# Operands of token blocks 2 to 4 made piece by piece around their first use, in a two-layer mixture of experts

**Trace summary.** The page is one execution under the profiler, slowest core; times in us unless marked ns, Lnnn a source line. Parts: engine busy times, 40 slices in busy tenths (PEclk is TensorE's granted clock), DMA queues, the critical chain, the costliest instruction groups (busy, mean ns, idle before and its releaser), DMA issues. The chain is left out here.

```text
span 1245.4 us, 23478 instructions
## 1 busy us (share of the span) xinstructions
PE 1166.1 (94%) x8563; PEld 1120.7 (90%) x8564; DVE 725.7 (58%) x1170; ACT 548.4 (44%) x1140; POOL 553.4 (44%) x644
## 2 busy tenths in 40 slices
PE   7899579999999864999999999989799999999999
PEld 7788569998999764999999999989799999999998
DVE  8998644443344268555555555585755656556554
ACT  5677425454445343443444444454434434434431
POOL 4476213354322127455455445373653653653610
PEclk9999889999999967999999999999899999999999
DMA  7786412443342131010010010112110010010002
GB/s 245 275 262 229 160 61 90 149 159 122 121 163 89 36 124 45 26 51 27 26 52 26 26 51 27 46 58 71 64 52 27 26 52 27 26 51 26 27 1 76
DMA packets 54844, 101.85 MB, mean 82 GB/s; under 512 B 7696, under 2 KB 33296, under 8 KB 54752
## 3 DMA queue, kind: packets, MB, share of 16 engines
q1 hardware_dynamic: 47776, 85.07, 20.9%
q0 software_dynamic: 3520, 10.82, 2.6%
q10 hardware_dynamic: 3456, 4.72, 1.0%
HBM read 85.85 MB, written 14.75 MB: 81 GB/s over the span
## 5 line engine op out<-in xcount | busy, mean ns | idle before, releaser
L999 PE MATMUL bank<-x_hi,a_hi 128*128 128x256 f32 x960 | 277.1, 289 | 31.0 <-DVE r_third L1970 13.9
L1001 PE MATMUL bank<-x_hi,a_lo 128*128 128x256 f32 x960 | 275.1, 287 | 0.0
L1000 PE MATMUL bank<-x_lo,a_hi 128*128 128x256 f32 x960 | 275.0, 286 | 0.0
L999 PE MATMUL bank<-quad_hi,act_hi 128*128 128x384 f32 x768 | 257.9, 336 | 0.0
L1000 PE MATMUL bank<-quad_lo,act_hi 128*128 128x384 f32 x768 | 257.4, 335 | 0.0
L1001 PE MATMUL bank<-quad_hi,act_lo 128*128 128x384 f32 x768 | 257.2, 335 | 0.0
L999 PEld LDWEIGHTS bank<-x_hi,a_hi 128*128 128x128 f32 x960 | 186.6, 194 | 33.6 <-DVE r_third L1970 14.2
L714 POOL TENSOR_TENSOR a_lo<-a_sums,a_hi 128x256 fp32r<-128x256 f32 x176 | 132.0, 765 | 158.3 <-ACT a_hi L1327 157.3
L1911 DVE SCALAR_TENSOR_TENSOR acc<-bank,pw,acc 128x384 f32<-128x384 f32 x168 | 103.5, 616 | 157.9 <-PE bank L1001 157.9
L1001 PEld LDWEIGHTS bank<-x_hi,a_lo 128*128 128x128 f32 x960 | 187.3, 195 | 0.0
L1000 PEld LDWEIGHTS bank<-x_lo,a_hi 128*128 128x128 f32 x960 | 187.0, 195 | 0.0
(11 more groups left out here) (238 smaller groups left out, 2090.6 us busy)
## 6 DMA issues: line engine op xcount, KB each, us to landing
inputs<-qka SPq DMA_DIRECT2D x24, 512.0 KB, 4.5
w1q<-w1b SPq DMA_DIRECT2D x16, 768.0 KB, 4.5
w_in<-w2b SPq DMA_DIRECT2D x16, 768.0 KB, 4.5
w_raw<-w1a SPq DMA_DIRECT2D x7, 1536.0 KB, 7.1
w_raw<-w2a SPq DMA_DIRECT2D x7, 1536.0 KB, 7.0
inputs<-gated SPq DMA_DIRECT2D x24, 256.5 KB, 3.0
vin<-v SPq DMA_DIRECT2D x24, 256.0 KB, 4.6
x_rows<-x_sb ACTq DMA_DIRECT2D x24, 192.0 KB, 2.8
```

The costliest lines, as they stand in the source:

```text
L999: pe.matmul(o, hi, x_hi, start=first, stop=False, skip_group_check=True)
L1000: pe.matmul(o, hi, x_lo, start=False, stop=False, skip_group_check=True)
L1001: return pe.matmul(o, lo, x_hi, start=False, stop=True, skip_group_check=True)
```

**Timings so far.**

| | before |
|---|---|
| median of 3 runs | 1246.02 us |
| the profiled execution | 1247.15 us |
| its span | 1245.4 us |
| TensorE busy | 1166.1 us (94%) |
| VectorE busy | 725.7 us (58%) |
| ScalarE busy | 548.4 us (44%) |
| GpSimd busy | 553.4 us (44%) |
| mean granted TensorE clock | 0.971 |

**Computes.**

```python
def _moe2_ref(x, domain_probs, w1, w2) -> np.ndarray:
    N, D = x.shape                      # 3072, 384
    E = w1.shape[0]                     # 4, inner width 1024
    p = domain_probs / (domain_probs.sum(-1, keepdims=True) + 1e-09)
    out = np.zeros((N, D), dtype=np.float32)
    for e in range(E):
        h = np.maximum(x @ w1[e], 0.0)
        out += p[:, e:e + 1] * (h @ w2[e])
    return out.astype(np.float32)
```

**Modification.** The sums, high parts and low parts of blocks 1, 2 and 3 are no longer made in one go, but in pieces that stand in the six slots of units 0 and 1, 14 and 15, 16 and 17. The shares of GpSimd in the low parts are 8, 7, 15 and 7 of 15 for the four blocks (8 each before). The tiles of block 2 are transposed in unit 13 instead of unit 14, and those of block 3 in the first three slots of unit 16, two in each, instead of in units 15 and 16; their loads move with them. In unit 1 ScalarE's high parts of the next A stand later.

```diff
-POOL_OPS = 8
+POOL_LOWS = [8, 7, 15, 7]
...
+        def lows_before(x):
+            return sum(POOL_LOWS[:x]), OPS * x - sum(POOL_LOWS[:x])
+
+        def ring_tiles(u, i):
+            if u == UNITS // 2 - 3:
+                return None, i
+            if u == UNITS // 2 and i < 3:
+                return SUBS + 2 * i, SUBS + 2 * i + 1
+            return None, None
...
             for u in range(UNITS):                      # GpSimd
                 q, _, _, _, b = unit_of(u)
                 if b == 0:
                     second_rest(q)
+                    if u == 0:
+                        x_rests(1, 0, 5)
                     if q + 1 < SETS:
                         pool.wait_ge(quad_w1_loaded, 16 * (q + 2))
                         pool.wait_ge(a_low, OPS * (q + 1))
                         for part in range(6):
+                            if u == 0 and part == 2:
+                                x_rests(1, 5, POOL_LOWS[1])
                             a_part(q + 1, part)
+                    if u == UNITS // 2:
+                        x_rests(3, 0, 5)
+                elif u == UNITS // 2 - 1:
+                    a_rests(q + 1, 0, 6)
+                    x_rests(2, 0, 4)
+                    a_rests(q + 1, 6, 9)
+                    x_rests(2, 4, 9)
+                    a_rests(q + 1, 9, 12)
+                    x_rests(2, 9, 12)
+                    a_rests(q + 1, 12, OPS)
+                    x_rests(2, 12, POOL_LOWS[2])
+                elif u == UNITS // 2 + 1:
+                    x_rests(3, 5, POOL_LOWS[3])
+                    a_rests(q + 1, 0, OPS)
                 elif q + 1 < SETS:
-                    for at in range(9):
-                        a_rest(q + 1, at)
-                    if u == UNITS // 2 - 1:
-                        for i in ORDER[0:POOL_OPS]:
-                            x_rest(2, i)
-                    for at in range(9, OPS):
-                        a_rest(q + 1, at)
-                if u == 0:
-                    for i in ORDER[0:POOL_OPS]:
-                        x_rest(1, i)
-                if u == UNITS // 2:
-                    for i in ORDER[0:POOL_OPS]:
-                        x_rest(3, i)
+                    a_rests(q + 1, 0, OPS)
...
             def between(u, i):                          # TensorE
+                before, after = ring_tiles(u, i)
+                if before is not None:
+                    pe.wait_ge(dy_used, SUBS * (u - 1) + i)
+                    turn_tile(d_y[(i + 1) % 2], ring[:, before % 3, :], ring_loaded[before % 3], before // 3 + 1)
                 if u >= 1:
                     second(u - 1, i)
...
+                if after is not None:
+                    if before is None:
+                        pe.wait_ge(dy_used, SUBS * (u - 1) + i)
+                    else:
+                        pe.wait_ge(raw_copied, GT + before + 1)
+                    turn_tile(d_y[(i + 1) % 2], ring[:, after % 3, :], ring_loaded[after % 3], after // 3 + 1)
...
+            def x_work(u, slot):                        # ScalarE
+                if u in (0, UNITS // 2):
+                    x = 1 if u == 0 else 3
+                    if slot == 4:
+                        x_highs(x, 0, 3)
+                    elif slot == 5:
+                        x_highs(x, 3, 5)
+                elif u in (1, UNITS // 2 + 1):
+                    x = 1 if u == 1 else 3
+                    if slot == 0:
+                        x_highs(x, 5, 7)
+                    elif slot == 1:
+                        x_highs(x, 7, 12)
+                    elif slot == 2:
+                        x_highs(x, 12, OPS)
+                elif u == UNITS // 2 - 1:
+                    if slot == 2:
+                        x_highs(2, 0, 4)
+                    elif slot == 3:
+                        x_highs(2, 4, 9)
+                    elif slot == 4:
+                        x_highs(2, 9, OPS)
...
+                cuts = (0, 0, 4, 8, 12) if u == 1 else (4, 6, 9, 12, 14)
...
+            def x_work(u, slot):                        # VectorE
+                if u in (0, UNITS // 2):
+                    x = 1 if u == 0 else 3
+                    if slot >= 3:
+                        x_sums(x, 2 * slot - 6)
+                        x_sums(x, 2 * slot - 5)
+                elif u in (1, UNITS // 2 + 1):
+                    x = 1 if u == 1 else 3
+                    if slot == 0:
+                        x_sums(x, 6)
+                    elif slot == 1:
+                        x_sums(x, 7)
+                        x_rest(x, POOL_LOWS[x], 9)
+                    elif slot == 2:
+                        x_rest(x, 9, 12)
+                    elif slot == 3:
+                        x_rest(x, 12, 14)
+                    elif slot == 4:
+                        x_rest(x, 14, OPS)
+                elif u == UNITS // 2 - 2 and slot == 5:
+                    x_sums(2, 0)
+                    x_sums(2, 1)
+                    x_sums(2, 2)
+                elif u == UNITS // 2 - 1:
+                    if slot == 0:
+                        x_sums(2, 3)
+                        x_sums(2, 4)
+                    elif slot == 1:
+                        x_sums(2, 5)
+                        x_sums(2, 6)
+                    elif slot == 2:
+                        x_sums(2, 7)
...
             def unit(u):                                # VectorE; one slot of six
...
                 rest(2, 1, 0, l)
                 rest(3, 0, 1, y)
-                if u == 0:
-                    x_sums(1, 0)
-                    x_sums(1, 1)
-                if u == UNITS // 2 - 1:
-                    x_rest(2)
                 if u >= 1:
                     accumulate(u - 1, 3)
+                x_work(u, 3)
                 dve.wait_ge(product_done, done + 14)
                 dve.wait_ge(combined, part_of + 5)
                 dve.tensor_tensor(r_third[:, :], r_third[:, :], m[:, :], ALU.subtract).then_inc(combined, 1)
```

More of the change, by code:

```diff
@@ L573, in _ @@
             quad_first(1)
-            sp.wait_ge(x_low_first, 2 * POOL_OPS)
-            sp.wait_ge(x_low_last, 2 * (OPS - POOL_OPS))
+            sp.wait_ge(x_low_first, lows_before(2)[0])
+            sp.wait_ge(x_low_last, lows_before(2)[1])
             quad_second(1)
@@ L581, in _ @@
                 if q == 8:
-                    for i in range(3, SUBS):
+                    for i in range(SUBS, SUBS + 3):
                         load_ring(i)
@@ L587, in _ @@
                 quad_second(q)
+                if q == 7:
+                    for i in range(3, SUBS):
+                        load_ring(i)
                 if q == 8:
-                    for i in range(SUBS, SUBS + 3):
-                        load_ring(i)
                     for i in range(0, SUBS, 2):
@@ L766, in second_rest, with x_rests, a_rests @@
                                        quad_hi[q % 2][:, cols].bitcast(F32), ALU.subtract).then_inc(quad_low, 1)
-            for i in ORDER[0:POOL_OPS]:
-                x_rest(0, i)
+            def x_rests(x, begin, end):
+                for i in ORDER[begin:end]:
+                    x_rest(x, i)
+            def a_rests(q, begin, end):
+                for at in range(begin, end):
+                    a_rest(q, at)
+            x_rests(0, 0, POOL_LOWS[0])
             for u in range(UNITS):
@@ L777, in _ @@
                         for part in range(6):
+                            if u == 0 and part == 2:
+                                x_rests(1, 5, POOL_LOWS[1])
                             a_part(q + 1, part)
-                elif q + 1 < SETS:
-                    for at in range(9):
-                        a_rest(q + 1, at)
-                    if u == UNITS // 2 - 1:
-                        for i in ORDER[0:POOL_OPS]:
-                            x_rest(2, i)
-                    for at in range(9, OPS):
-                        a_rest(q + 1, at)
-                if u == 0:
-                    for i in ORDER[0:POOL_OPS]:
-                        x_rest(1, i)
-                if u == UNITS // 2:
-                    for i in ORDER[0:POOL_OPS]:
-                        x_rest(3, i)
+                    if u == UNITS // 2:
[12 more added lines that the diff above has]
+                    a_rests(q + 1, 0, OPS)
+                elif q + 1 < SETS:
+                    a_rests(q + 1, 0, OPS)
         @block.tensor
@@ L1010, in product @@
                     x = g * BLOCKS + b
-                    if at < POOL_OPS:
-                        pe.wait_ge(x_low_first, POOL_OPS * x + at + 1)
+                    if at < POOL_LOWS[x]:
+                        pe.wait_ge(x_low_first, lows_before(x)[0] + at + 1)
                     else:
-                        pe.wait_ge(x_low_last, (OPS - POOL_OPS) * x + at - POOL_OPS + 1)
+                        pe.wait_ge(x_low_last, lows_before(x)[1] + at - POOL_LOWS[x] + 1)
                 for h in range(2):
@@ L1045, in between @@
```

(84 more changed lines are left out.)

**Predicted.** TensorE was taken to bound the second mixture stage, waiting only around the making of the B operands. 5.8 + 3 - 4 was given as about 4.5 us won, 1241.5 us, range 1234 to 1249 us.

**Outcome.** Change in run time: +0.65%.

| | before | changed |
|---|---|---|
| median | 1245.53 us (6 runs, 1244.59 to 1250.53) | 1254.64 us (6 runs, 1253.36 to 1256.11) |
| the profiled execution | 1247.15 us | 1255.4 us |
| its span | 1245.4 us | 1253.6 us |
| TensorE busy | 1166.1 us | 1172.8 us |
| VectorE busy | 725.7 us | 713.4 us |

The changed kernel takes 1.0065 times the time of before, 95% interval 1.0045 to 1.0085: it is slower by 0.65%. (The ratio of the two medians is 1.0073, that of the two means, 1254.79 and 1246.67 us, is 1.0065.)

What follows compares the result with a forecast made beforehand.

Steps and rivals of the forecast that it cites:

- 5.8 + 3 - 4: Block 2 wins 5.8 us, block 1 about 3 us, and block 3 loses about 4 us.
- the list of the waits in the unit of first use: Block 1: 16 us of waits go, 13 come; block 3: 6.1 us of slots added, 0.5 and 2.0 us taken off.
- Block 2: Unit 15: low parts all go to GpSimd, so the 4.4 us wait and 1.4 us of lowered clock go, 5.8 us.
- The wait of the last product of unit 0: Unit 0: only four sums stay ahead of VectorE's subtraction, so the 13.9 us wait becomes about 4.
- The start of unit 1: Unit 1, block 1: its start still waits some 2 us.
- The slots behind an accumulate: Units 1 and 17: operands finished behind accumulates cost 1.3 us in three slots and 2.2 us in another, 6.1 us per unit.
- The first slot of units 1 and 17: Unit 1: the operand behind GpSimd's pieces waits about 1 us; no such wait was named for unit 17.
- The start of unit 17: Block 3: the 5.1 us late start loses only 0.5 us, since GpSimd's weight sums still precede the x_lo.
- The clock: Unit 15's 1.4 us clock cost goes; renewed falls in units 1 and 17, 2.6 us each, only in the slower case.
- way to be slower: Units 1 and 17: doubled VectorE operations and clock falls, slots 5 us more in all, about 1250 us; slower 0.2.
- GpSimd beside VectorE: Slower case: VectorE's 0.4 us operations take twice as long while GpSimd works beside them.

**Why the prediction was wrong.**

The forecast was a gain of 4.5 us (1241.5 us, range 1234 to 1249; its terms 5.8 + 3 - 4 add up to 4.8); measured was a loss of 0.65%, 1254.64 us against 1245.53. The main cause is the order of the pieces of token blocks 1 and 3 in the unit of their first use, units 1 and 17. They are finished there behind work that TensorE has only just released, so TensorE waits for a new chain in slot after slot, and its clock falls again between the waits. The numbers that show it: with these pieces taken back and those of block 2 kept, the kernel took 1240.38 us, 0.9935 times the kernel before; with the same pieces and the same work, but VectorE's pieces ahead of the accumulate of their slot and two sums one slot earlier, it took 1236.76 us, 0.9902 times.

The step that failed is the list of the waits in the unit of first use: it took slot 0 (the first sixth of the unit) as all but free, where the waits came to 6.4 us more than forecast. With it failed the clock, which the sum left as it was. By place, units 0 and 1 were to win 3 us and lost 4.2; units 13 to 17 were to win 1.8 us and lost 3.9. Step by step:

**Block 2: right in kind, a little less in size.** Forecast was a gain of 5.8 us: the 4.4 us wait of unit 15 and 1.4 us of half clock behind it. In the changed kernel TensorE was busy for all of 825 to 843 us at clock 1.00. With block 2 alone in pieces the median fell from 1247.47 to 1240.38 us and the span from 1245.4 to 1240.2 us, of which 4.5 us lie in units 13 to 17 (134.0 us against 138.5).

**The wait of the last product of unit 0: right.** It was to fall from 13.9 us to about 4 and fell to 3.4 us, since only four sums were left ahead of the subtraction that it waits for. The start of unit 1, forecast to wait some 2 us, waited 1.6 us.

**The slots behind an accumulate: right, as waits.** In slots 1 to 4 of units 1 and 17 VectorE's pieces stand behind the accumulate of the slot (the adding up of a part of the second layer, which TensorE has to deliver first). The forecast had 6.1 us of TensorE's time for this in each of the two units; measured were 6.8 us in unit 1 and 5.6 us in unit 17. So the price of this order was known; what the forecast did not ask is whether it had to be paid. The chain in slot 1 of unit 1 of the changed kernel, from the timelines of VectorE, ScalarE and TensorE:

```profile
490.43 0.62 DVE L2008 TENSOR_SCALAR acc<-bank,pw 128x384 f32<-128x384 f32 x1 [2.22 <-PE bank L1027]
490.96 0.57 DVE L1915 TENSOR_TENSOR x_sums<-raw_spare 128x256 f32<-128x256 f32 x1
491.57 0.43 DVE L1951 SCALAR_TENSOR_TENSOR x_sums<-x_sums,raw_spare 128x256 f32<-128x256 f32 x1
492.53 0.76 DVE L1961 TENSOR_TENSOR x_lo<-x_sums,x_hi 128x256 fp32r<-128x256 f32 x2 [0.54 <-ACT x_hi L1350]
...
492.02 1.02 ACT L1350 CAST x_hi<-x_sums 128x256 fp32r<-128x256 f32 x3 [8.79 <-DVE x_sums L1951]
```

VectorE stood idle for 2.22 us until TensorE released the accumulate, and then did the accumulate, two sums and, over ScalarE, the low part; TensorE took up its product at 493.11 us, 2.00 us late. The sums and the low part need nothing of the accumulate and could have been done in the idle time, but VectorE works in program order, and the accumulate stood ahead of them. The Trainium skill says so in general ("PSUM — Partial Sum Buffer", section "Engine vs sequencer instructions": the queues of ScalarE, VectorE and GpSimd are strict FIFO), and the trace agrees, with VectorE idle for 2.22 us ahead of two sums whose inputs were long there. With the pieces ahead of the accumulate, and nothing else changed, TensorE's waits for VectorE's x_lo fell from 12.4 to 4.1 us and the kernel took 1243.42 us.

**The first slot of units 1 and 17: missed.** The forecast had 1 us in slot 0 of unit 1 and nothing in slot 0 of unit 17. But the low part of operand 2 is written over the sum that operand 9 is made from, so it waits for the two sums of operand 9, and these stood behind the accumulate of slot 0. VectorE, GpSimd and again GpSimd in the changed kernel:

```profile
479.31 0.62 DVE L2008 TENSOR_SCALAR acc<-bank,pw 128x384 f32<-128x384 f32 x1 [2.60 <-PE bank L1027]
479.85 0.41 DVE L1915 TENSOR_TENSOR x_sums<-raw_spare 128x256 f32<-128x256 f32 x1
480.30 0.42 DVE L1915 TENSOR_TENSOR x_sums<-x_sums 128x256 f32<-128x256 f32 x1
...
480.80 0.72 POOL L770 TENSOR_TENSOR x_lo<-x_sums,x_hi 128x256 fp32r<-128x256 f32 x1 [5.15 <-DVE x_sums L1915]
481.48 0.74 POOL L698 TENSOR_TENSOR a_sums<-w1q 128x256 f32<-128x256 f32 x1
```

GpSimd was idle for 5.15 us, the product started at 481.67 us after 2.39 us of waiting, and since GpSimd has four weight sums between this low part and the next, the following product waited 2.59 us more (it started at 485.21 us; the forecast had about 1 us for it). In unit 17 it is 2.39 us again. That is 6.4 us above the forecast, and with the two sums one slot earlier the kernel took 1245.04 us, 9.6 us less.

**The start of unit 17: right in kind, and a little more.** Forecast was 4.6 us in place of 5.1, since the weight sums of GpSimd still precede the x_lo of block 3; it was 5.7 us. VectorE and GpSimd in the changed kernel, the sums that the first low part waits for, then GpSimd's last weight sum and that low part:

```profile
868.80 1.30 DVE L1915 TENSOR_TENSOR x_sums<-raw_main,x_sums 128x256 f32<-128x256 f32 x2
...
873.30 0.91 POOL L698 TENSOR_TENSOR a_sums<-w1q,a_sums 128x256 f32<-128x256 f32 x1
874.17 0.91 POOL L770 TENSOR_TENSOR x_lo<-x_sums,x_hi 128x256 fp32r<-128x256 f32 x1
```

The sums were done at 870.1 us and the high part at 867.4 us, but GpSimd came to the low part at 874.17 us, and TensorE started at 875.22 us. So about 4 of the 5.7 us (an estimate from these rows) are the weight sums ahead of the low part: the order again, and one that no run here changed for block 3.

**The clock: mis-sized.** The sum left it as it was apart from unit 15, and put further falls into its way to be slower, at 2.6 us for each of the two units. In slices of 2 us of the traces, TensorE's busy time times the missing share of the clock comes to 3.0 us around unit 1 (from 464 us on) before and 6.5 us after the change, and to 4.1 and 5.1 us in units 13 to 17, although unit 15 lost its fall. Early in unit 0, where nothing had been changed, the clock happened to rise sooner in the changed kernel's trace, so over all of units 0, 1 and 13 to 17 its cost grew by 3.2 us (10.0 to 13.2), and TensorE's idle time there by 3.0 us (28.8 to 31.8). These are estimates; some 2 of the 8.2 us are left in TensorE's busy time and are not explained. The way to be slower that was named ended at about 1250 us, itself outside the stated range; it had the falls right in kind, but not the waits of the first slot.

**GpSimd beside VectorE: not the cause.** The way to be slower also had VectorE's 0.4 us operations take twice as long beside GpSimd. One low part of 128x256 took 0.92 us beside an operation of GpSimd and the next, without one, 0.41 us in the changed kernel's timeline (VectorE's first row and second row, then GpSimd):

```profile
498.98 0.92 DVE L1961 TENSOR_TENSOR x_lo<-x_sums,x_hi 128x256 fp32r<-128x256 f32 x1
499.82 0.41 DVE L1961 TENSOR_TENSOR x_lo<-raw_spare,x_hi 128x256 fp32r<-128x256 f32 x1
...
498.90 0.72 POOL L727 TENSOR_TENSOR a_lo<-a_sums,a_hi 128x256 fp32r<-128x256 f32 x1
```

The Trainium skill has the rule ("SBUF — State Buffer", section "Summary: rules for kernel authors": of a VectorE operation with two inputs in SBUF and a GpSimd operation that reads SBUF, the later one waits for the other), and the durations agree with it. But the waits behind the accumulates came to 12.4 us where 12.2 were forecast, VectorE's busy time fell from 725.7 to 713.4 us with the change, and with the same operations in another order 17.9 us were won back.

What stays open: whether blocks 1 and 3 could be made ready wholly ahead of units 1 and 17, and what low parts of block 3 ahead of GpSimd's weight sums would bring; neither was tried.

**What to carry to other kernels.**

Before work is cut into pieces, write down for each piece what its engine waits for just ahead of it: a piece behind an operation that the bound engine has just released is a wait of a whole chain, here 1.1 to 2.4 us per slot, while the same piece a little earlier ran in idle time (11.2 us won by putting it one operation earlier, 9.6 us by putting two sums one slot earlier, each with the same work). A forecast that prices such waits should also ask which order would avoid them. Follow reads as well as writes of a buffer that is used in place, since a low part that overwrites a sum waits for the last reader of the sum. Making the operands of block 2 in the unit before their first use was a plain gain; finishing those of blocks 1 and 3 in the unit of their first use was a gain for block 1 only in the right order (50.6 against 56.0 us), and for block 3 no gain was seen in either (134.8 us in the better one, against 134.0 in one go).

**What the hardware showed that was not expected.**

Many short waits can cost more clock than one long one. Within the 13.9 us wait of unit 0 before the change the granted clock fell to its half level (1.2 GHz) and stayed there until about 489 us, which cost 3.0 us (busy time times the missing share of the clock, an estimate from the rows of 2 us). The row of the kernel before:

```profile
480.00:490.00 10.00, 7.26 (x35) 7.00 (x36) 6.80 (x10) 7.68 (x22) 6.48 (x9) 0.56 0.01 2
```

The waits of 3.4, 1.6, 2.4, 2.6 and 2.0 us in the changed kernel came with three such stretches, which cost 6.5 us. A wait of 2.00 us that ended at 493 us was followed by a fall (0.72 for 492 to 498 us); with waits of up to 1.7 us in unit 1 of the kernel with both changes of order the clock stood at 1.00 for 478 to 506 us.
